# An attention stage: the sinks' product as one fp32r matmul of high and low parts, and three casts moved to later steps

## The chip, the cores and the metric

The kernel runs on one core of one Trainium2 chip. The metric is the time of one execution on the device, in microseconds (us). Engines are called as in the profile: PE is TensorE (PEld its weight loads), DVE is VectorE, ACT is ScalarE, POOL is GpSimd, SP issues DMAs.

## The reference

Three stages follow each other: attention with sinks and a sliding window, a mixture of experts, and a dense layer with a rational activation. The change touches the first alone. Batch is 2, 8 heads, 768 positions, head size 64, 4 sinks, window 128; everything is float32.

```
scores = scale * q @ k.T
keep   = (key < n_sink) | (0 <= query - key < window)
scores = where(keep, scores, -1e9);  a = exp(scores - max);  a = a / (sum(a) + 1e-9)
out    = a @ v
```

A query tile of 128 rows needs the keys of its own tile, those of the tile before, and the first four keys (the sinks).

## The kernel before

**Groups and steps.** A batch entry and half of its heads (4 heads) is a group: four groups, n = 0 to 3. A group has six query tiles, i = 0 to 5, one per step, so j = 6n + i runs over 24 steps. For each step and head there is a score tile against 256 keys (128 where i is 0), and where i is 2 or more, four sink columns besides, which lie outside the window.

**Types.** fp32r is a reduced form of float32 that TensorE multiplies in one pass; a float32 matmul shows as two records. q and k are split into a high part (rounded to fp32r) and a low part (the rest). The probabilities are transposed and multiplied by v in float32, and so are those of the sinks: the 16 sink probabilities of the four heads (`sink_probs`, 128 x 16) are transposed to 16 x 128 and multiplied by `v_sink` (16 x 264: each head's four rows of v in its own columns, zeros elsewhere, and a column of ones for the row sums).

**The order of the work** is written out by hand, per engine, as a loop over j with lags:

- TensorE, turn j (loop at L339): `transpose(j-2)`, `score(j)` with the sink scores of step j+1, `weigh(j-3)`. A transpose of the sinks' probabilities stands ahead of the eight others (L309) and waits for `sinks_packed`. `weigh` begins with the sink product (L330) and goes on with the matmuls against v (L335).
- ScalarE: `evacuate(j-2)` copies the transposed probabilities out of PSUM (L383), and after them those of the sinks (L385); `exponentials(j-1)` (L393) ends with packing the sink probabilities (L399); then casts of q to fp32r (`high_q`, L362) and the sinks' keys.
- VectorE: `softmax(j-1)` scales and masks the scores (L445) and takes the row maximum (L453); `place_sinks(j)` (L468); `normalise(j-4)` (L475, L477, L480), for which the sink scores and the weighing of a later step wait; then casts of k (`high_k`, L488).
- POOL subtracts the high parts from k (L235) and q (L244), one third of a group at a time.
- SP loads k and q by thirds into one buffer each. A load of the next group waits until the low parts of the same third have been made.

The casts for group n+1 are made in group n, after the steps with i = 1, 3 and 5. So in the first group they stand in turns 2, 4 and 6.

Where an instruction waits, all that is queued behind it on its engine waits too.

Of the kernel before, what the change touches and what calls it, by code (L numbers as in the profile page):

```python
# [7 lines left out]
AX_X = mybir.AxisListType.X  # L8
F32 = mybir.dt.float32
# [37 lines left out]
def attention(nc, z, keep, q, k, v, v_first, w_route, coef, rows_dram, mixed_dram, n_sink, window):  # L47
# [14 lines left out]
    assert n_sink * G <= P and 1 <= window <= P and n_sink >= 1 and z.QT == 2 * THIRDS  # L62

    with ExitStack() as ctx:
# [12 lines left out]
        v_sink = [sb(f"v_sink{g}", [G * n_sink, G, VW]) for g in range(2)]  # L77
        mask = sb("mask", [P, 3, 2 * P])
        probs = [sb(f"probs{i}", [P, G, W]) for i in range(2)]
        sink_probs = [sb(f"sink_probs{i}", [P, G * n_sink]) for i in range(2)]  # L80
        probsT = [sb(f"probsT{i}", [P, G, 2, P]) for i in range(2)]
        sink_probsT = [sb(f"sink_probsT{i}", [G * n_sink, P]) for i in range(2)]
# [16 lines left out]
        sink_probsT_ps = sink_ps[0:G * n_sink, 0:P]  # L99
# [25 lines left out]
        evacuated = sem("evacuated")  # L125
        sink_evac = sem("sink_evac")
        summed = sem("summed")
# [15 lines left out]

        def sink_step(j):

            n, i = place(j)
            return n * SINK_TILES + i - 2

        block = ctx.enter_context(nc.Block())

        @block.sync
        def _(sp):

            for n in range(GROUPS):
# [12 lines left out]
                if n == 0:  # L167
                    sp.wait_ge(zeroed, 7)
                    sp.wait_ge(sink_ones, 4)
# [4 lines left out]
                sp.dma_start(v_sink[g][:, :, 0:z.DH], v_first[b, g]).then_inc(v_loaded[g], 16)  # L174

            sp.dma_start(keep.w_route[:, :, 0:z.E + 1], w_route.rearrange("(k p) c -> p k c", p=P)).then_inc(keep.w_route_loaded, 16)
            sp.dma_start(keep.coef_sb[:], coef.unsqueeze(0).to_broadcast([P, 6])).then_inc(keep.coef_loaded, 16)

            for b in range(z.B):
                sp.wait_ge(normed, 2 * (b + 1) * z.QT)  # L180
                for rows in (rows_dram, mixed_dram):
                    sp.dma_start(rows[b * z.S:(b + 1) * z.S, :].rearrange("(t p) d -> p t d", p=P),
                                 keep.x_tok[:, b * z.QT:(b + 1) * z.QT, :]).then_inc(keep.rows_stored, 16)

        @block.gpsimd
        def _(pool):
# [14 lines left out]
            for g in range(2):  # L201
                pool.memset(v_sink[g][:], 0.0).then_inc(zeroed, 1)
                pool.memset(v_sb[g][:, :, :, z.DH + 1:], 0.0).then_inc(zeroed, 1)
                pool.memset(v_sb[g][:, :, :, z.DH:z.DH + 1], 1.0).then_inc(zeroed, 1)
# [5 lines left out]
            for g in range(2):  # L210

                ones = v_sink[g][:, :, z.DH]
                pool.wait_ge(zeroed, 6)
                pool.wait_ge(ones_ready, 1)
                pool.affine_select(out=ones, in_=keep.ones[0:G * n_sink, 0:G], compare_op=ALU.is_ge, fill=0.0, base=0,
                                   pattern=[[-n_sink, G]], channel_multiplier=1).then_inc(sink_ones, 1)
                pool.wait_ge(sink_ones, 2 * g + 1)
                pool.affine_select(out=ones, in_=ones, compare_op=ALU.is_ge, fill=0.0, base=n_sink - 1,
                                   pattern=[[n_sink, G]], channel_multiplier=-1).then_inc(sink_ones, 1)

# [3 lines left out]
                               pattern=[[-1, P]], channel_multiplier=1).then_inc(ones_ready, 1)  # L224

            for count in range(1, GROUPS * THIRDS):
# [17 lines left out]
                pool.tensor_tensor(q_hi, raw[1][z.DH:, p], q_hi.bitcast(F32), ALU.subtract).then_inc(q_low_ready, 1)  # L244

        @block.tensor
        def _(pe):
# [49 lines left out]
            def transpose(j):  # L297
                n, i = place(j)
                lo, hi = cols(i)
                pe.wait_ge(exped, G * (j + 1))  # L300
                if j >= 1:

                    pe.wait_ge(evacuated, 2 * j)
                if i >= 2:
                    pe.wait_ge(sinks_packed, sink_step(j) + 1)
                    if sink_step(j) > 0:

                        pe.wait_ge(sink_evac, sink_step(j))
                    pe.transpose(sink_probsT_ps, sink_probs[j % 2][:], keep.ident[:])  # L309
                for h in range(G):  # L310
                    for side in range(lo // P, 2):
                        mm = pe.transpose(probsT_ps[:, h, side, :], probs[j % 2][:, h, side * P:(side + 1) * P], keep.ident[:])
                    if h % 2 == 1:
                        mm.then_inc(transposed, 1)

            def weigh(j):
# [10 lines left out]
                if i >= 2:  # L327
                    pe.wait_ge(sink_evac, sink_step(j) + 1)
# [10 lines left out]
            for j in range(STEPS + LAG_O):  # L339
# [3 lines left out]
                if j < STEPS:  # L343
                    score(j)
                if j >= LAG_O:
# [3 lines left out]
        def _(act):  # L349
# [24 lines left out]
            def evacuate(j):  # L374
# [5 lines left out]
                for half in range(2):  # L380
                    heads = slice(half * G // 2, (half + 1) * G // 2)
                    act.wait_ge(transposed, 2 * j + half + 1)
                    act.activation(probsT[j % 2][:, heads, side:, :], probsT_ps[:, heads, side:, :], ACT.Copy).then_inc(evacuated, 1)  # L383
                if i >= 2:
                    act.activation(sink_probsT[j % 2][:], sink_probsT_ps, ACT.Copy).then_inc(sink_evac, 1)  # L385

            def exponentials(j):
# [6 lines left out]
                if i >= 2:  # L394

                    act.wait_ge(exped, G * (j + 1))
                    if j >= 2:
                        act.wait_ge(transposed, 2 * (j - 1))
                    act.activation(sink_probs[j % 2][:].rearrange("p (h n) -> p h n", h=G), probs[j % 2][:, :, 2 * P:W], ACT.Copy).then_inc(sinks_packed, 1)  # L399
# [6 lines left out]
            for j in range(STEPS + LAG_T):  # L406
                if 0 <= j - LAG_T < STEPS:
                    evacuate(j - LAG_T)
                if 0 <= j - 1 < STEPS:
                    exponentials(j - 1)  # L410
                    n, i = place(j - 1)
# [3 lines left out]
                    if n + 1 < GROUPS:  # L415
                        if i % 2 == 1:
                            high_q((n + 1) * THIRDS + i // 2)
                        if i == 4:
                            sink_keys(n + 1)

        @block.vector
        def _(dve):

            c = third(0)
# [29 lines left out]

            def place_sinks(j):
# [6 lines left out]
                if i >= 4:  # L462

                    dve.wait_ge(sinks_packed, sink_step(j) - 1)
                elif sink_step(j) > 0:

                    dve.wait_ge(sinks_packed, n * SINK_TILES)
# [22 lines left out]
            for j in range(STEPS + 1 + LAG_O):  # L490
                if 0 <= j - 1 < STEPS:
                    softmax(j - 1)
                if j == 1:
                    low_q(1)
                if j < STEPS and place(j)[1] >= 2:
# [1103 lines left out]
```

## Time and profile before

| | us |
|---|---|
| median of 3 runs | 573.92 |
| lowest and highest | 572.84 to 578.25 |
| the profiled execution's own time | 569.62 |
| its span, first to last instruction | 567.2 |

The busy times over the span are PE 542.3 (96%), DVE 397.1 (70%), ACT 316.6 (56%) and POOL 275.2 (49%). Read the profile by stage: attention reaches to about 121 us, the mixture to about 285, the dense layer to the end. The views used below are the timeline (instructions in order of time, neighbours of one line merged; in square brackets how long the engine sat idle before, and what ended it), the stretches (busy time of each engine between two times), and the groups of instructions by line. A duration merged over several instructions is the time from the first start to the last end.

### The profile page before, as it was taken

How to read it: one execution, taken by the hardware profiler on the slowest of the kernel's cores; microseconds unless marked ns; L12 is line 12 of the kernel's file. 1: busy time of each engine (PE TensorE's matmuls, PEld its weight loads, DVE VectorE, ACT ScalarE, POOL GpSimd, SP SyncE). 2: the span in 40 equal slices, each digit the busy share in tenths (PEclk: the TensorE clock that was granted, in tenths of full speed). 3: DMA queues.
4: the chain of work that ended last, by engine and by line, in shares of the span. 5: the costliest groups of instructions: out<-in, count | busy, mean ns of one | idle time of the engine just before them, and what ended most of it. 6: DMA issues, size and time to landing. Idle time of an engine off the chain costs nothing. (4 is left out here: it accounts for less than half of the span.)

```text
span 567.2 us, 9107 instructions
## 1 busy us (share of the span) xinstructions
PE 542.3 (96%) x3198; PEld 471.5 (83%) x3199; DVE 397.1 (70%) x419; ACT 316.6 (56%) x558; POOL 275.2 (49%) x232
## 2 busy tenths in 40 slices
PE   8899999989889999999599999999999999999997
PEld 8889999878879999999487888888888888888885
DVE  4978786613615356666419998988888988888885
ACT  6867686616024144655137777557565556665653
POOL 7946552000221111110008998876766676767662
PEclk9999999969999999999989999999999999999999
DMA  9946290039839499997241122001000000100001
GB/s 291 316 175 177 105 277 6 2 135 368 313 106 296 161 324 382 397 396 286 67 149 31 44 82 86 20 1 75 18 20 0 1 1 2 74 1 0 1 1 74
DMA packets 41255, 74.59 MB, mean 131 GB/s; under 512 B 15727, under 2 KB 15727, under 8 KB 41216
## 3 DMA queue, kind: packets, MB, share of 16 engines
q1 hardware_dynamic: 38048, 65.11, 32.8%
q10 hardware_dynamic: 1728, 5.24, 3.0%
q0 software_dynamic: 1440, 3.73, 2.0%
q8 instruction: 23, 0.38, 0.3%
q14 instruction: 16, 0.13, 0.1%
HBM read 63.26 MB, written 11.80 MB: 132 GB/s over the span
## 5 line engine op out<-in xcount | busy, mean ns | idle before, releaser
L1497 DVE RECIPROCAL den<-den 128x512 f32<-128x512 f32 x48 | 160.9, 3351 | 31.2 <-POOL den L1299 31.2
L1299 POOL TENSOR_TENSOR den<-den,side 128x512 f32<-128x512 f32 x47 | 61.0, 1298 | 73.1 <-ACT den L1423 73.1
L1350 PE MATMUL moe_h_ps<-x_hi,work 128*128 128x512 f32 x376 | 94.2, 393 | 0.2 <-ACT x_hi L1404 0.2
L1350 PEld LDWEIGHTS moe_h_ps<-x_hi,work 128*128 128x128 f32 x376 | 70.6, 188 | 16.7 <-ACT x_hi L1404 0.4
L906 PEld LDWEIGHTS logits_ps<-x_tok,w_sb 128*128 128x128 f32 x576 | 65.6, 192 | 1.8 <-issue 1.1
L906 PE MATMUL logits_ps<-x_tok,w_sb 128*128 128x128 f32 x576 | 65.9, 275 | 0.9 <-ACT x_tok L949 0.9
L1301 POOL TENSOR_TENSOR g<-g,square 128x512 f32<-128x512 f32 x48 | 62.5, 1302 | 5.1 <-ACT g L1428 5.1
L1417 ACT ACTIVATE square<-moe_h_ps 128x512 f32<-128x512 f32 x47 | 28.1, 597 | 61.5 <-PE moe_h_ps L1350 61.5
L1291 POOL TENSOR_TENSOR g_lo<-g,g_hi 128x512 fp32r<-128x512 f32 x47 | 60.9, 1296 | 0.1
L1369 PE MATMUL o_ps<-w_out_hi,g_hi 128*128 128x512 f32 x144 | 58.0, 403 | 0.3 <-ACT g_hi L1445 0.3
L1370 PE MATMUL o_ps<-w_out_lo,g_hi 128*128 128x512 f32 x144 | 56.7, 394 | 0.0
L547 DVE TENSOR_TENSOR w_lo<-w_raw,w_hi 128x1024 fp32r<-128x1024 f32 x32 | 37.9, 1220 | 25.2 <-ACT w_hi L538 25.2
L1350 PE MATMUL moe_h_ps<-x_lo,work 128*128 128x512 f32 x188 | 50.2, 389 | 0.0
L1445 ACT ACTIVATE g_hi<-g 128x512 fp32r<-128x512 f32 x48 | 30.5, 636 | 28.8 <-DVE g L1502 21.9
L335 PEld LDWEIGHTS out_ps<-v_sb,probsT 128*128 128x128 f32 x336 | 39.3, 192 | 5.2 <-issue 4.5
L335 PE MATMUL out_ps<-v_sb,probsT 128*128 128x66 f32 x336 | 42.3, 278 | 0.0
L1350 PEld LDWEIGHTS moe_h_ps<-x_lo,work 128*128 128x128 f32 x188 | 35.3, 188 | 7.3
L538 ACT ACTIVATE w_hi<-w_raw 128x1024 fp32r<-128x1024 f32 x32 | 31.6, 1046 | 17.1 <-PE route_xT_ps L919 14.2
L1363 PE MATMUL o_ps<-w_out_hi,g_lo 128*128 128x512 f32 x144 | 41.0, 396 | 0.0
L393 ACT ACTIVATE probs<-probs,neg_max 128x260 f32<-128x260 f32 (+2 forms) x96 | 39.1, 480 | 1.7 <-DVE neg_max L453 1.7
L517 POOL DMA_INDIRECT xs<-rows_dram,slot_token x9 | 9.4, 1045 | 63.1 <-DVE x_tok L1093 49.2
L235 POOL TENSOR_TENSOR work<-k_raw,work 128x1024 fp32r<-128x1024 f32 x11 | 26.0, 2365 | 27.8 <-DVE work L488 24.5
(185 smaller groups left out, 1040.9 us busy)
## 6 DMA issues: line engine op xcount, KB each, us to landing
w_raw<-in_w SPq DMA_DIRECT2D x32, 512.0 KB, 7.7
w_sb<-in_w SPq DMA_DIRECT2D x8, 2048.0 KB, 12.2
k_raw<-in_k SPq DMA_DIRECT2D x12, 512.0 KB, 4.4
q_raw<-in_q SPq DMA_DIRECT2D x12, 512.0 KB, 4.5
x_tok<-in_w_in ACTq DMA_DIRECT2D x8, 512.0 KB, 6.4
v_sb<-in_v SPq DMA_DIRECT2D x4, 768.0 KB, 6.3
rows_dram<-x_tok SPq DMA_DIRECT2D x2, 1536.0 KB, 6.0
mixed_dram<-x_tok SPq DMA_DIRECT2D x2, 1536.0 KB, 10.8
```

What stands on the lines that cost most here:

```text
L335: mm = pe.matmul(sums_ps[:, h, :], probsT[j % 2][:, h, side, :], v_sb[g][:, i - 1 + side, h, :], start=i < 2 and side == (1 if i == 0 else ...
L393: act.activation(row, row, ACT.Exp, bias=neg_max[j % 2][:, h:h + 1], scale=1.0).then_inc(exped, 1)
L547: nc.vector.tensor_tensor(keep.w2_lo[:, f, :], keep.w2_raw[:, f, :], keep.w2_hi[:, f, :].bitcast(F32), ALU.subtract).then_inc(keep.w2_lo_r ...
L906: mm = pe.matmul(h_ps[:, f, :], w1_sb[par][:, k, f * P:(f + 1) * P], xT[:, k, :], start=k == 0, stop=k == z.KD - 1)
L1291: pool.tensor_tensor(g_lo[c % 2][:], g[c % DEEP][:], g_hi[c % 2][:].bitcast(F32), ALU.subtract).then_inc(g_lo_ready, 1)
L1299: pool.tensor_tensor(den[d][:], den[d][:], side[c % 2][:], ALU.add).then_inc(den_ready, 1)
L1301: pool.tensor_tensor(g[d][:], g[d][:], square[c % 2][:], ALU.mult).then_inc(num2_ready, 1)
L1350: mm = pe.matmul(bank(n), w[:, k, f], x[:, k, :], start=part == 0 and k == 0, stop=part == len(parts) - 1 and k == z.KD - 1)
L1363: return pe.matmul(o_ps[i][:], g_lo[c % 2][:, tok(i)], w_high(c), start=False, stop=c == C - 1)
L1369: pe.matmul(o_ps[i][:], g_hi[c % 2][:, tok(i)], w_high(c), start=c == 0, stop=False)
L1370: pe.matmul(o_ps[i][:], g_hi[c % 2][:, tok(i)], w_low(c), start=False, stop=False)
L1497: nc.vector.reciprocal(den[d][:], den[d][:]).then_inc(inv_ready, 1)
```

## The change

It has two parts.

**The sink product.** The sink probabilities are kept as high and low parts, each twice, side by side: 64 columns in the order (v high or low, probability high or low, head, sink). Rows of v come four times, two blocks as high and two as low part. One fp32r matmul of 64 rows then adds all four products, where a float32 one had 16 rows. For this ScalarE's packing writes the high part (twice, 32 columns) and VectorE a new low part (`low_sinks`, 32 columns). The sinks' transpose goes behind the scores in TensorE's turn, and its copy out of PSUM behind the exponentials on ScalarE. POOL splits v's sink rows once per group, after its last subtraction for that group (`split_v_sink`), and no longer makes the ones; VectorE makes them at the start. The array of v's sink rows is four times as long.

**The casts.** Those of k and q for the second group come after steps 3, 4 and 5 of the first group, instead of 1, 3 and 5, and the sinks' keys after step 5 instead of 4. The other groups keep their places.

```diff
+        def turn_of(n, i):
+            third_of = {3: 0, 4: 1, 5: 2} if n == 0 else {1: 0, 3: 1, 5: 2}
+            return third_of.get(i) if n + 1 < GROUPS else None
+        def sink_parts(j, low):
+            both = sink_probs[j % 2][:].rearrange("p (v w h n) -> p v w h n", v=2, w=2, h=G)
+            return both[:, :, 1 if low else 0]
+        def sink_weights(j):
+            return probs[j % 2][:, :, 2 * P:W].unsqueeze(1).to_broadcast([P, 2, G, n_sink])
...
+            def split_v_sink(n):
...
+                pool.wait_ge(v_loaded[g], 32 * (b + 1))
...
+                pool.tensor_scalar(v_sink[g][:], v_first_raw[g][:], 1.0, None, ALU.mult).then_inc(v_sink_high, 1)
+                pool.wait_ge(v_sink_high, n + 1)
+                pool.tensor_tensor(v_sink[g][low], v_first_raw[g][low], v_sink[g][low].bitcast(F32), ALU.subtract).then_inc(v_sink_ready, 1)
...
-                    pe.wait_ge(sinks_packed, sink_step(j) + 1)
...
-                    pe.transpose(sink_probsT_ps, sink_probs[j % 2][:], keep.ident[:])
...
+            def transpose_sinks(j):
+                    pe.wait_ge(sinks_low, sink_step(j) + 1)
...
+                    pe.transpose(sink_probsT_ps, sink_probs[j % 2][:].bitcast(F32), keep.ident[:]).then_inc(sinks_turned, 1)
...
                 if j < STEPS:
                     score(j)
+                if 0 <= j - LAG_T < STEPS:
+                    transpose_sinks(j - LAG_T)
                 if j >= LAG_O:
                     weigh(j - LAG_O)
...
+            def evacuate_sinks(j):
+                    act.wait_ge(sinks_turned, sink_step(j) + 1)
                     act.activation(sink_probsT[j % 2][:], sink_probsT_ps, ACT.Copy).then_inc(sink_evac, 1)
...
+            def low_sinks(j):
+                dve.wait_ge(sinks_packed, sink_step(j) + 1)
+                nc.vector.tensor_tensor(sink_parts(j, True), sink_weights(j), sink_parts(j, False).bitcast(F32), ALU.subtract).then_inc(sinks_low, 1)
...
-                    if i % 2 == 1 and n + 1 < GROUPS:
-                        high_k((n + 1) * THIRDS + i // 2)
+                    if turn_of(n, i) is not None:
+                        high_k((n + 1) * THIRDS + turn_of(n, i))
```

## Rows read from the trace of the kernel before

**Rows 1.** Stretches: us, busy us (instructions) per engine, granted clock, DMA share, GB/s
```profile
0.00:121.60 121.60, 114.47 (x890) 106.12 (x891) 83.80 (x149) 83.16 (x197) 57.47 (x46) 0.98 0.50 157
...
74.05:100.12 26.07, 25.47 (x208) 23.74 (x208) 19.65 (x37) 18.68 (x47) 9.47 (x4) 1.00 0.46 144
```

**Rows 2.** Timeline of TensorE's weight loads in turn 17: start us, us, instruction
```profile
78.22 0.90 PEld L312 LDWEIGHTS probsT_ps<-ident,probs 128*128 128x128 f32 x8
79.09 1.02 PEld L275 LDWEIGHTS scores_ps<-work,early 128*128 128x128 f32 x8
80.24 0.29 PEld L330 LDWEIGHTS out_ps<-v_sink,sink_probsT 16*128 16x128 f32 x2
80.88 1.86 PEld L335 LDWEIGHTS out_ps<-v_sb,probsT 128*128 128x128 f32 x16 [0.34 <-issue]
82.60 0.14 PEld L309 LDWEIGHTS sink_ps<-ident,sink_probs 128*16 128x16 f32 x1
```

**Rows 3.** Groups of instructions by line: the placing of the sinks' scores
```profile
L468 DVE TENSOR_REDUCE probs<-out_ps 128x16 f32<-128x32 f32 x16 | 2.9, 184 | 2.6 <-PE out_ps L335 2.6
```

**Rows 4.** Timeline of turn 15 and the start of turn 16
```profile
70.08 0.91 PEld L312 LDWEIGHTS probsT_ps<-ident,probs 128*128 128x128 f32 x8
70.89 1.08 ACT L383 ACTIVATE probsT<-probsT_ps 128x512 f32<-128x512 f32 x2 [1.36 <-PE probsT_ps L312]
71.86 1.71 ACT L393 ACTIVATE probs<-probs,neg_max 128x260 f32<-128x260 f32 x4
73.61 0.21 ACT L399 ACTIVATE sink_probs<-probs 128x16 f32<-128x16 f32 x1
74.05 0.09 PEld L309 LDWEIGHTS sink_ps<-ident,sink_probs 128*16 128x16 f32 x1 [0.71 <-ACT probs L393]
```

**Rows 5.** Timeline of the first group, turns 2 to 4
```profile
16.00 0.69 DVE L488 CAST work<-k_raw 128x1024 fp32r<-128x1024 f32 x1 [0.97 <-DMA k_raw<-in_k]
16.86 0.91 PEld L312 LDWEIGHTS probsT_ps<-ident,probs 128*128 128x128 f32 x8
17.28 1.06 ACT L362 ACTIVATE q_split<-q_raw 128x1024 fp32r<-128x1024 f32 x1 [0.61 <-DMA q_raw<-in_q]
18.25 1.06 ACT L383 ACTIVATE probsT<-probsT_ps 128x512 f32<-128x512 f32 x2
21.27 0.09 PEld L309 LDWEIGHTS sink_ps<-ident,sink_probs 128*16 128x16 f32 x1 [0.49 <-ACT probs L393]
```

**Rows 6.** Timeline, instructions of VectorE and POOL that overlap, and a wait
```profile
5.24 1.23 DVE L426 TENSOR_TENSOR work<-k_raw,work 128x1024 fp32r<-128x1024 f32 x1 [5.09 <-ACT work L354]
5.37 1.14 POOL L218 TENSOR_SCALAR_AFFINE_SELECT v_sink<-v_sink 16x4 f32<-16x4 f32 x1
21.61 2.37 POOL L244 TENSOR_TENSOR q_split<-q_raw,q_split 64x1024 fp32r<-64x1024 f32 x1
22.46 2.07 DVE L488 CAST work<-k_raw 128x1024 fp32r<-128x1024 f32 x1
27.40 0.42 DVE L480 TENSOR_TENSOR x_tok<-out_ps,row_inv 128x256 f32<-128x256 f32 x1
27.88 0.29 PEld L330 LDWEIGHTS out_ps<-v_sink,sink_probsT 16*128 16x128 f32 x2 [0.56 <-DVE x_tok L480]
```

**Rows 7.** Timeline of turn 16, VectorE and POOL after a cast
```profile
76.21 1.23 DVE L445 SCALAR_TENSOR_TENSOR probs<-scores_ps,mask 128x1024 f32<-128x1024 f32 x1
76.30 2.37 POOL L235 TENSOR_TENSOR work<-k_raw,work 128x1024 fp32r<-128x1024 f32 x1 [3.67 <-DVE work L488]
78.67 0.18 DVE L468 TENSOR_REDUCE probs<-out_ps 128x16 f32<-128x32 f32 x1
78.98 2.38 POOL L244 TENSOR_TENSOR q_split<-q_raw,q_split 64x1024 fp32r<-64x1024 f32 x1 [0.32 <-ACT q_split L362]
```

**Rows 8.** Last weighing of attention: a stretch, and weight loads in the timeline
```profile
117.00:118.00 1.00, 1.00 (x7) 0.81 (x5) 0.46 (x2) 0.00 (x0) 0.00 (x0) 0.69 0.00 0
...
117.19 3.34 PEld L335 LDWEIGHTS scores_ps<-v_sb,probsT 128*128 128x128 f32 x16 [0.34 <-issue]
```

More of the change, by code:

```diff
@@ L8 @@
 AX_X = mybir.AxisListType.X
+AX_XY = mybir.AxisListType.XY
 F32 = mybir.dt.float32
@@ L61, in attention @@
     W = 2 * P + n_sink
-    assert n_sink * G <= P and 1 <= window <= P and n_sink >= 1 and z.QT == 2 * THIRDS
+    assert 2 * n_sink * G == P // 4 and 1 <= window <= P and n_sink >= 1 and z.QT == 2 * THIRDS
     with ExitStack() as ctx:
@@ L76, in attention @@
         v_sb = [sb(f"v_sb{g}", [P, z.QT, G, VW]) for g in range(2)]
-        v_sink = [sb(f"v_sink{g}", [G * n_sink, G, VW]) for g in range(2)]
+        SINKS = G * n_sink
+        v_first_raw = [sb(f"v_first_raw{g}", [4 * SINKS, G, VW]) for g in range(2)]
+        v_sink = [sb(f"v_sink{g}", [4 * SINKS, G, VW], F32R) for g in range(2)]
         mask = sb("mask", [P, 3, 2 * P])
         probs = [sb(f"probs{i}", [P, G, W]) for i in range(2)]
-        sink_probs = [sb(f"sink_probs{i}", [P, G * n_sink]) for i in range(2)]
+        sink_probs = [sb(f"sink_probs{i}", [P, 4 * SINKS], F32R) for i in range(2)]
         probsT = [sb(f"probsT{i}", [P, G, 2, P]) for i in range(2)]
-        sink_probsT = [sb(f"sink_probsT{i}", [G * n_sink, P]) for i in range(2)]
+        sink_probsT = [sb(f"sink_probsT{i}", [4 * SINKS, P], F32R) for i in range(2)]
         neg_max = [sb(f"neg_max{i}", [P, G]) for i in range(2)]
@@ L208, in _ @@
             pool.memset(mask[:, 1, 0:n_sink], 0.0).then_inc(masks_ready, 1)
[L210 to L219, printed above, removed]
             pool.memset(keep.w_route[:], 0.0).then_inc(zeroed, 1)
@@ L314, in transpose @@
                         mm.then_inc(transposed, 1)
+            def transpose_sinks(j):
+                _, i = place(j)
+                if i >= 2:
+                    pe.wait_ge(sinks_low, sink_step(j) + 1)
+                    if sink_step(j) > 0:
+                        pe.wait_ge(sink_evac, sink_step(j))
+                    pe.transpose(sink_probsT_ps, sink_probs[j % 2][:].bitcast(F32), keep.ident[:]).then_inc(sinks_turned, 1)
             def weigh(j):
@@ L414, in _ @@
                         high_q(2)
[L415 to L419, printed above, removed]
+                    if turn_of(n, i) is not None:
+                        high_q((n + 1) * THIRDS + turn_of(n, i))
+                    if n + 1 < GROUPS and i == (5 if n == 0 else 4):
+                        sink_keys(n + 1)
         @block.vector
         def _(dve):
+            dve.wait_ge(ident_ready, 1)
+            for g in range(2):
+                dve.wait_ge(zeroed, 3 * (g + 1))
+                nc.vector.tensor_reduce(v_first_raw[g][:, :, z.DH], keep.ident[0:4 * SINKS, 0:4 * SINKS].rearrange("p (w h n) -> p h w n", w=4, h=G),
+                                        AX_XY, ALU.add).then_inc(sink_ones, 1)
             c = third(0)
@@ L494, in _ @@
                     low_q(1)
+                if 0 <= j - LAG_T < STEPS and place(j - LAG_T)[1] >= 2:
+                    low_sinks(j - LAG_T)
                 if j < STEPS and place(j)[1] >= 2:
@@ L500, in _ @@
                     n, i = place(j - 1)
-                    if i % 2 == 1 and n + 1 < GROUPS:
-                        high_k((n + 1) * THIRDS + i // 2)
+                    if turn_of(n, i) is not None:
+                        high_k((n + 1) * THIRDS + turn_of(n, i))
 class Kept:
```

48 lines of the change are left out of this document (33 added, 15 removed).

## The prediction, made before the changed kernel was run

> **What bounds the kernel now.** I read the page first: TensorE is busy 96% of the span, but that is a mean over three stages, and the change lies wholly in the first, attention, which ends at about 121 us. Then the stretch of one steady group (six steps): TensorE busy 25.47 of 26.07 us at the full granted clock, against 19.65 for VectorE and 18.68 for ScalarE [rows 1]. So in the steady groups each microsecond taken from TensorE is worth nearly a microsecond, until another engine is about 4 us per step long.
>
> I call TensorE's loop pass j "turn j": transposes of step j-2, scores of step j, weighing of step j-3. The timeline of turn 17 shows its sequence: transposes, scores, sink product, 16 value matmuls, next turn [rows 2]. The sink product holds TensorE from 80.24 to 80.88, 0.64 us. There is no idle time but 0.34 us of the weight loader, inside those 0.64.
>
> Turn 15 is the other kind: it has no sink product, and the next turn starts only after a wait. The transposes at 70.08 release the first evacuation at 70.89, the exponentials behind it on ScalarE start at 71.86 and end at 73.57, the packing of the sinks runs to 73.82, and the next turn starts at 74.05 [rows 4]. This ring (transposes, evacuation, exponentials, transposes) takes 3.97 us; without the packing it would take about 3.7. No turn that waits for it can be shorter.
>
> In the first group the cast of k in turn 2 waits 0.97 us for its DMA and that of q 0.61 us, so that evacuation 1 starts at 18.25, though its transposes began at 16.86; turn 4 starts at 21.27 [rows 5].
>
> **The change part by part.** *The product.* 16 matmuls leave TensorE at 0.64 us each. For the new one I have two bounds: eight fp32r matmuls of 256 columns take 1.02 us, 0.13 each [rows 2], and the old product's 0.64 would be the price if nothing were won. I take 0.14 (same type, 264 columns): 0.50 less in each of 16, **-8.0 us**, as far as TensorE stays the one waited for. The new stationary tile has the same 128 columns, and the sinks' transpose keeps its moving columns; I take both at no change.
>
> *Packing off the ring.* The transposes of the probabilities no longer wait for the packing. In turns 10, 16 and 22 (one per group) and in turn 25 about 0.25 us each [rows 4], **-1.0**.
>
> *Casts out of turn 2.* Both waits for DMA go. Evacuation 1 can follow its transposes by 0.81 us as in [rows 4], at 17.67; exponentials 2 from 18.64 to 20.35; turn 4 starts near 20.55 instead of 21.27, **-0.7**. SP's queue: the second group's raw loads are issued as before; those of the third wait for POOL's subtractions, which end up to 5 us later, but these tiles are needed from turn 8 on, over 10 us after. The larger rows of v's sinks are 64 KB in a queue of 512 KB loads: nothing.
>
> *New work.* The low part on VectorE has 32 columns, like the placing of sinks, at 0.18 us, of which about 0.1 shows between starts [rows 3, 7]. ScalarE's packing and evacuation keep their count and go behind the exponentials. POOL gets two instructions of 264 columns per group; at the subtraction's 2.37 us for 1024 columns [rows 7] that is 0.6 each, after its last subtraction of a group, with the product that needs them at least two turns off.
>
> What is late next is VectorE's normalisation, which now stands behind the low part, and on which TensorE's sink scores or weighing wait. In a shortened steady turn, the maximum of the step before ends some 0.7 us after the turn's start, the low part, placing and normalisation take 1.1, and TensorE wants the result at about 1.9: slack of 0 to 0.3. I charge **+0.2** for turns 16 and 22, where it just touches, and **+0.5** for turn 24, whose weighing comes early.
>
> *Casts in turns 4, 5, 6.* The trace shows that VectorE's cast and POOL exclude each other: 0.68 us alone, 2.07 when it began inside POOL's subtraction, and its end lies 0.55 after that one's end. The next sink product waited for the normalisation, 0.56 us at the weight loader [rows 6]. That loss goes (**-0.4**). But three casts now follow each other at about 4 us, while each starts 2 x 2.37 us of POOL's work: the second and third casts will both fall into the q subtraction of the one before and be held by 1 to 1.6 us. I walked it: turn 4 from 20.55, sink scores wait 0.2 for normalisation 0; cast 4 is held to 28.6 in turn 5; the maximum of step 5 then ends near 31.1, and the weighing in turn 6 starts 0.8 late; cast 5 is held to 34.05, and the sink scores of turn 7 start 0.6 late. Sum **+1.6**.
>
> *The low part against POOL.* One more exclusion stands in [rows 6]: POOL's tiny select started at 5.37 and took 1.14 us, until VectorE's subtraction of two SBUF tensors (5.24 to 6.47) had ended. The low part is such a subtraction too. After a cast in a full step it comes 2.46 us after the cast's end (maximum and placing, 76.21 to 78.67), and POOL's k subtraction ends at that same moment (76.30 + 2.37), with 0.31 us to the next one [rows 7], about 0.15 after the change. I take it that it slips in there. In turn 7 the step before is a half one, the low part comes 1.1 us early and is held to the subtraction's end: **+1.15**. In turns 13 and 19 the same hold is covered by slack.
>
> The Trainium skill, GPSIMD Engine Reference, section Specifications, says that POOL's SBUF interfaces are shared with VectorE, with contention from instructions in a two-port mode or with two SBUF inputs. By it the sum keeps the +1.15; without it, it would be 1.15 better; the select's row agrees with it.
>
> **Sum:** -8.0 - 1.0 - 0.7 + 0.2 + 0.5 - 0.4 + 1.6 + 1.15 = -6.65. What follows attention starts at its end and moves with it. The last weighing already ran at the lower of the two clock levels, 3.34 instead of 1.86 us [rows 2, 8]; I leave it there. If the clock held for it, 1.5 more would be won; if the weighing before it also fell, 1.5 less.
>
> The profiled execution took 569.62 us (567.2 span and 2.4 around it), which is 4.3 below the median of the runs, 573.92. I take the sum off the median: **567.3**.
>
> **Rivals.** *A: the product is not cheaper.* A mix of fp32r with fp32 in one accumulation, or 264 columns, might cost what two passes did. Against: scores in fp32r run at 0.13 between fp32 transposes [rows 2]. Then 8.0 us are missing, 575.3 by the sum; but of the 3.45 us of waits charged above some 3.0 would vanish behind the longer product: 572.3. Chance 0.08. It also stands for the change not doing what it says.
>
> *B: VectorE takes TensorE's place.* If normalisation is later by 0.3 us than walked, each of some 14 turns loses about that: 4.2 less, 571.5. For: the slack is 0 to 0.3, and VectorE has about 3.5 us of work per step with the low part, 4.2 with a cast. Against: its mean, 19.65 + 0.5 in 24 us [rows 1], leaves room. Chance 0.22.
>
> *C: POOL wins the gap (the slower side).* If POOL's q subtraction starts before the waiting low part each time, that is held a further 2.37 us, and with it normalisation. In turns 5, 6, 7, 11, 13, 17 and 19 TensorE then waits about 2.2 us: 7 x 2.2 - 6.65 = +8.75, 582.7. It decides from the fourth such turn on. For: 0.15 us is little, and the arrival agrees with the subtraction's end only to some hundredths. Against: in [rows 6] VectorE's instruction at 5.24 got in between two of POOL's. Chance 0.10.
>
> *D: the clock falls earlier.* The fall at 117 us came in weighings with little between them [rows 8]; the change shortens what lies between. Half clock for one weighing per group would cost 4 x 1.5: 573.3. Against: the clock is 1.00 in all of a steady group, waits included [rows 1]. Chance 0.05.
>
> **How the numbers follow.** Forecast 0.55, A 0.08, B 0.22, C 0.10, D 0.05. Forecast's own range: 6.65 plus 1.5 (clock) plus 1.15 (no hold) gives 564.6; with 1.5 lost and 1 us more of waits 569.8. Runs scatter by about 2 us around their median, so 562.8 below; above, the range takes in A, B and D and leaves out C: 574.0. A measurement of this kernel can tell about 1% (5.7 us, below 568.2) from no change. Of the forecast's 0.55 some 0.46 lies below that; with B's better half (0.06) faster is 0.52; slower is C and what little A and D reach, 0.10; within 1% 0.38.
>
> **What would show it.** Right: one sink product per step, its value matmuls starting 0.1 to 0.2 us behind it; turn 16 starting without the packing as its releaser; two casts near 2 us and one near 0.7 in the first group; the low part starting within 0.1 us of the end of POOL's k subtraction; end of attention near 114. Wrong: a sink product near 0.6 (A); TensorE waiting for x_tok in most turns (B); low parts that last 2 us or start after POOL's q subtraction (C); a granted clock under 1.00 before the last two weighings (D). A longer routing stage, or gathers that don't move with attention's end, would also make it wrong, since I move them at no cost.

## The result, and the profile after

The changed kernel takes **565.97 us** (median of 4 runs, 564.11 to 566.47), the kernel before 573.62 beside it: a ratio of 0.9865, 95% interval 0.9827 to 0.9904, or 7.65 us less. The forecast was 567.3. Ratios here and below leave out runs more than 1.5% above the fastest of their kernel; medians and ranges are of all runs.

The two profiled executions differ by only 3.3 us: 569.62 and 566.32, spans of 567.2 and 564.6. Attention gives all of the 2.6 us between the spans: its last `x_tok` (the normalised output of a step) starts at 118.48 us, at 121.17 before, and the first gather of the mixture at 151.67, at 154.27 before. Starts of turns in the timeline split that (first weight load for the transposes of the probabilities):

| turn | before | after |
|---|---|---|
| 4 | 21.30 | 20.38 |
| 7 | 34.75 | 34.34 |
| 8 | 39.48 | 41.20 |
| 10 | 48.00 | 49.67 |
| 16 | 74.08 | 74.70 |
| 22 | 100.16 | 99.74 |
| 25 | 112.91 | 112.29 |
| last `x_tok` | 121.17 | 118.48 |

Up to turn 10 the changed kernel loses 1.67 us, from there to turn 25 it wins 2.29, and behind that 2.07.

The steady group after, in stretches with columns as in [rows 1]:

```profile
49.67:74.70 25.03, 24.46 (x204) 23.16 (x204) 21.05 (x42) 19.74 (x49) 15.84 (x8) 1.00 0.57 162
74.70:99.74 25.04, 24.45 (x204) 23.15 (x204) 20.57 (x41) 18.79 (x48) 11.10 (x6) 1.00 0.51 156
```

A group takes 25.03 us, 1.04 less than in [rows 1], with TensorE busy for the same share of it, and VectorE busy 0.9 to 1.4 us more. A wait in turn 16 and the product of turn 17, in the timeline of TensorE's matmuls, answer to [rows 2] (L328 are the sinks' scores, L351 is the sinks' transpose, L369 the product, L374 the matmuls against v):

```profile
77.17 0.58 PE L328 MATMUL out_ps<-k_sink,early 128*128 128x8 f32 x4 [0.42 <-DVE x_tok L539]
...
81.30 0.27 PE L351 MATMUL sink_ps<-ident,sink_probs 128*64 128x128 f32 x1
81.50 0.39 PE L369 MATMUL out_ps<-v_sink,sink_probsT 64*128 64x264 f32 x1
81.82 2.00 PE L374 MATMUL out_ps<-v_sb,probsT 128*128 128x66 f32 x16
```

The product stands once and holds TensorE from 81.50 to 81.82: **0.32 us**, half the old 0.64, not the 0.14 of the forecast. And the sinks' scores of turn 16 wait 0.42 us for `x_tok`. VectorE and POOL around it, timeline:

```profile
77.70 2.37 POOL L267 TENSOR_TENSOR work<-k_raw,work 128x1024 fp32r<-128x1024 f32 x1 [3.62 <-DVE work L547]
80.00 0.18 DVE L512 TENSOR_TENSOR sink_probs<-probs,sink_probs 128x32 fp32r<-128x32 f32 x1
80.21 2.39 POOL L276 TENSOR_TENSOR q_split<-q_raw,q_split 64x1024 fp32r<-64x1024 f32 x1
80.32 0.19 DVE L527 TENSOR_REDUCE probs<-out_ps 128x16 f32<-128x32 f32 x1
```

The low part (L512) slips in between POOL's two subtractions, as forecast, and costs 0.32 us up to the placing (L527), where the forecast had 0.1.

The first group, VectorE, POOL and TensorE's wait in turn 7:

```profile
22.68 0.68 DVE L547 CAST work<-k_raw 128x1024 fp32r<-128x1024 f32 x1
26.01 2.38 POOL L276 TENSOR_TENSOR q_split<-q_raw,q_split 64x1024 fp32r<-64x1024 f32 x1
26.91 2.03 DVE L547 CAST work<-k_raw 128x1024 fp32r<-128x1024 f32 x1
...
31.54 2.35 POOL L276 TENSOR_TENSOR q_split<-q_raw,q_split 64x1024 fp32r<-64x1024 f32 x1
32.16 2.29 DVE L547 CAST work<-k_raw 128x1024 fp32r<-128x1024 f32 x1
34.52 2.38 POOL L267 TENSOR_TENSOR work<-k_raw,work 128x1024 fp32r<-128x1024 f32 x1 [0.63 <-DVE work L547]
35.68 1.27 DVE L512 TENSOR_TENSOR sink_probs<-probs,sink_probs 128x32 fp32r<-128x32 f32 x1
...
37.84 0.58 PE L328 MATMUL out_ps<-k_sink,q_split 128*128 128x8 f32 x4 [1.40 <-DVE x_tok L539]
38.82 2.81 PE L374 MATMUL out_ps<-v_sb,probsT 128*128 128x66 f32 x16
```

One cast takes 0.68 us, the second and third 2.03 and 2.29, until POOL's q subtraction has ended; the low part of turn 7 is held 1.27. All that was forecast. What follows was not: the 16 value matmuls take 2.81 us instead of 2.00. Stretches of the same time, columns as above:

```profile
37.00:38.00 1.00, 0.17 (x2) 0.20 (x2) 0.93 (x4) 0.39 (x2) 0.96 (x1) 1.00 0.11 41
...
39.00:40.00 1.00, 1.00 (x10) 1.00 (x10) 1.00 (x1) 0.00 (x0) 0.81 (x2) 0.91 0.51 205
40.00:41.00 1.00, 1.00 (x7) 1.00 (x6) 0.07 (x1) 0.00 (x0) 0.92 (x2) 0.50 0.58 111
```

TensorE idles between 36 and 38, and its granted clock then reads 0.50 from 40 to 43 us (1.2 instead of 2.4 GHz). At the end it is the other way round: the last weighing, 3.34 us at the lower level in [rows 8], runs at the full clock.

```profile
116.03 1.86 PEld L374 LDWEIGHTS scores_ps<-v_sb,probsT 128*128 128x128 f32 x16
```

### The profile page after: what moved, and what is told of

Same layout as the page of the kernel before. It is cut to its first block and busy times, and to the rows that moved or that the text cites. A ratio compares the mean times of both kernels' runs of the same rounds, so it can differ in the third digit from the quotient of the medians.

```text
span 564.6 us, 9102 instructions
## 1 busy us (share of the span) xinstructions
PE 536.9 (95%) x3182; PEld 467.8 (83%) x3183; DVE 402.9 (71%) x437; ACT 317.5 (56%) x558; POOL 278.4 (49%) x236
## 3 DMA queue, kind: packets, MB, share of 16 engines
q1 hardware_dynamic: 38816, 65.30, 33.6%
## 5 line engine op out<-in xcount | busy, mean ns | idle before, releaser
L374 PE MATMUL out_ps<-v_sb,probsT 128*128 128x66 f32 x336 | 42.7, 280 | 0.0
L374 PEld LDWEIGHTS out_ps<-v_sb,probsT 128*128 128x128 f32 x336 | 40.1, 195 | 2.0
```

Source lines behind the costliest of these rows:

```text
L374: mm = pe.matmul(sums_ps[:, h, :], probsT[j % 2][:, h, side, :], v_sb[g][:, i - 1 + side, h, :], start=i < 2 and side == (1 if i == 0 else ...
```

## Experiments: why the runs gained more than the two traces

Theory 1: the profiled execution of before, 569.62 against a median of 573.92, met shorter waits where the casts stood than the typical run does. Theory 2: the profiled executions are typical, and the rest lies behind attention or in scatter.

**The kernel before once more** (no edit).

> The unchanged kernel, looked at again. The profiled execution of before took 569.62 us while its timed runs took 572.84 to 578.25; the two profiled executions (before and changed) differ by only 3.3 us, the medians by 7.65. Theory 1: the profiled execution of before was a short one, and a second look shows about 572 to 574 us, with some stretch of attention or routing at the lower clock or with longer waits that the first did not have. Theory 2: the first look is typical of what a profile takes; the second shows 569 to 570 us and the timed runs are longer for a reason that no profile shows.

It took 573.23 us (569.85 to 577.16, ratio 1.0012, 0.9974 to 1.0049), 572.01 in its profile. Timeline of the casts in turn 2:

```profile
15.38 2.36 POOL L244 TENSOR_TENSOR early<-q_raw,early 64x1024 fp32r<-64x1024 f32 x1 [0.17 <-POOL work L235]
16.72 1.57 DVE L488 CAST work<-k_raw 128x1024 fp32r<-128x1024 f32 x1 [1.56 <-DMA k_raw<-in_k]
17.98 1.06 ACT L362 ACTIVATE q_split<-q_raw 128x1024 fp32r<-128x1024 f32 x1 [1.17 <-DMA q_raw<-in_q]
20.99 0.58 PE L294 MATMUL out_ps<-k_sink,early 128*128 128x8 f32 x4 [1.90 <-DVE probs L468]
```

The same subtraction of POOL and the same sinks' scores in the first trace of before:

```profile
16.05 2.90 POOL L244 TENSOR_TENSOR early<-q_raw,early 64x1024 fp32r<-64x1024 f32 x1 [0.17 <-POOL work L235]
...
19.40 0.58 PE L294 MATMUL out_ps<-k_sink,early 128*128 128x8 f32 x4 [0.44 <-DVE probs L468]
```

The stretches behind them in the second trace:

```profile
20.00:22.00 2.00, 1.01 (x9) 1.04 (x10) 1.97 (x3) 1.23 (x4) 1.86 (x2) 1.00 1.00 379
...
24.00:26.00 2.00, 2.00 (x11) 2.00 (x10) 0.74 (x2) 1.59 (x4) 1.18 (x1) 0.50 1.24 206
```

The waits for DMA are 1.56 and 1.17 us where [rows 5] had 0.97 and 0.61. In the first trace the cast began at 16.00, 0.05 us ahead of POOL's q subtraction, and POOL was the one held (2.90 us instead of 2.36); here POOL was first, and the cast is held (1.57 us instead of 0.69). The sinks' scores then wait 1.90 us instead of 0.44, and TensorE's clock falls to 0.50. Turn 5 starts at 28.46 instead of 25.44.

Theory 1 is borne out for the first group, where this trace loses 2.5 us up to turn 10, but that is not its whole surplus of 3.1 us in span. Its last weighing ran at the full clock (1.86 us, where [rows 8] have 3.34), and from the last `x_tok` to the end it took 2.0 us more than the first, in work that is the same: theory 2 holds in part as well. Of 63 more runs of before, the 13 with a mean granted clock of 0.987 or above have a median of 570.38 us, the 21 with 0.977 or below one of 574.33. So longer runs have more time at the lower clock; where it falls in them, these runs don't tell. This second trace had 0.987 itself, and the first 0.985.

**Each part alone.** The product with the casts back at steps 1, 3, 5, and the kernel before with the new cast steps:

```diff
-            third_of = {3: 0, 4: 1, 5: 2} if n == 0 else {1: 0, 3: 1, 5: 2}
+            third_of = {1: 0, 3: 1, 5: 2}
...
```

> The changed kernel with the casts back after steps 1, 3 and 5 of the first group. In the trace of the changed kernel turn 9 starts at 46.13 us, in that of before at 44.00, although four sink products by then are 0.3 us shorter each. Theory: the moved casts cost the first group some 3 us (POOL holds two casts and one low part, TensorE waits 1.4 us in turn 7 and its clock falls to half from about 40 to 43 us); so this kernel is about 3 us faster than the changed one, 562 to 564 us, turn 9 starts near 43, and no clock under 1.00 before the last weighings. Rival: the moved casts bring what was forecast (0.7 us at turn 4 and more), and this kernel is 0 to 2 us slower than the changed one.

> The kernel before with the casts of the second group moved to steps 3, 4 and 5 of the first, and the float32 sink product kept. Theory: turn 4 starts 0.9 us earlier than before, and then two casts are held by POOL (about 2 us each instead of 0.7), so that turn 9 starts 0 to 1.5 us later than the 44.00 of before; 573 to 575.5 us. There is no low part here, so TensorE's long wait in turn 7 and the fall of the clock at 40 us should be missing or small. Rival: without the low part the moved casts are a gain of 1 us or more, 572.5 us or less.

The product alone: 570.22 us, ratio 0.9939 (0.9903 to 0.9975), 2.7 less than before by the medians. The casts alone: 568.87, ratio 0.9922 (0.9888 to 0.9957), 4.1 less. The intervals overlap, so which part is the larger is not shown. But the casts, for which the forecast had a loss of 0.5 (-0.7 - 0.4 + 1.6), are a gain, and my expectations for both kernels fell; that of the casts went to the rival. With the product alone, the cast in turn 2 and the low part, timeline:

```profile
16.88 1.52 DVE L547 CAST work<-k_raw 128x1024 fp32r<-128x1024 f32 x1 [2.18 <-DMA k_raw<-in_k]
23.33 1.61 DVE L512 TENSOR_TENSOR sink_probs<-probs,sink_probs 128x32 fp32r<-128x32 f32 x1
```

A stretch of it:

```profile
30.00:32.00 2.00, 2.00 (x11) 2.00 (x11) 0.86 (x4) 0.31 (x1) 1.54 (x1) 0.50 0.88 260
```

The wait for DMA is 2.18 us, the low part is held 1.61, and the clock stays at 0.50 from 24 to 32 us; turn 6 starts at 36.13, at 30.36 before. With the casts alone none of the moved casts waits for a DMA, and the clock is 1.00 from 20 to 36 us, though the second and third cast are held to 2.32 and 2.39 us. Its stretch in which the others lost their clock:

```profile
24.00:28.00 4.00, 4.00 (x33) 3.52 (x32) 3.84 (x7) 3.86 (x10) 3.79 (x2) 1.00 0.90 204
```

The five traces side by side, in us, by the same starts of turns:

| trace | turn 3 to turn 10 | turn 10 to last `x_tok` | last `x_tok` to the end |
|---|---|---|---|
| before | 31.1 | 73.2 | 446.1 |
| before once more | 33.6 | 71.6 | 448.1 |
| product alone | 35.8 | 68.8 | 447.0 |
| casts alone | 30.8 | 71.6 | 448.8 |
| changed | 32.8 | 68.8 | 446.1 |

Behind turn 10 the product gives 2.8 us wherever the casts stand, and the casts give nothing; the 73.2 holds the slow last weighing of [rows 8], which no other trace has. Up to turn 10 the three traces with a cast in turn 2 differ by 4.7 us. The traces with the casts at steps 3, 4 and 5 and with nothing done twice, those of the sections below included, lie at 30.8 to 31.3 us, and that of the changed kernel alone at 32.8. From mean to mean, the casts are worth some 2 of the 4.1 us, as an estimate. The last column differs by 2.7 us without any change there, so single traces can't say where the rest lies.

## Experiments: the lower clock in the first group

**Fillers where TensorE idles**, into an unused part of a bank in turn 7, ahead of the wait for `x_tok`:

```diff
+                    if j == 7:
+                        keep_warm(pe, keep, sink_ps[:, P:2 * P], 5)
                     if j >= 4:
                         pe.wait_ge(normed, j - 3)
```

> The changed kernel with five 128x128 fp32 matmuls into an unused part of a bank in turn 7, between the scores and the wait for x_tok, where TensorE idles 1.40 us at 37.8 us in the changed kernel and its granted clock then reads 0.50 from 40 to 43 us. Theory (the idle time takes the clock): the granted clock stays at 0.9 or above from 39 to 44 us, turn 8 takes 4.4 to 4.6 us instead of 4.93, the value matmuls of turn 7 1.86 us instead of 2.62, and turn 10 starts 1.2 to 2.0 us earlier (at 47.7 to 48.5 instead of 49.67); the time is 1 to 2 us below the changed kernel, 564 to 565. Rival (the lower clock there has another cause, or comes in some runs only): the clock falls as before, and the five matmuls cost up to 0.1 us.

TensorE in turn 7, timeline (L575 are the fillers, a float32 matmul showing as two records):

```profile
35.94 1.28 PE L575 MATMUL sink_ps<-ident 128*128 128x128 f32 x10
37.41 0.61 PE L330 MATMUL out_ps<-k_sink,q_split 128*128 128x8 f32 x4 [0.20 <-DVE x_tok L541]
38.43 2.00 PE L376 MATMUL out_ps<-v_sb,probsT 128*128 128x66 f32 x16
```

The stretch in which the clock was low in the changed kernel:

```profile
40.00:41.00 1.00, 1.00 (x11) 1.00 (x11) 0.44 (x3) 0.25 (x1) 0.86 (x2) 1.00 0.91 254
```

The low part is held 1.27 us as before, but the clock stays at 1.00; the value matmuls take 2.00 us, turn 8 4.01 instead of 4.93, and turn 10 starts at 47.70: 1.97 earlier, 0.33 of it present already in turn 7.

This looks like the theory, but it does not show it. The kernel with spare products of the next section is the changed kernel up to turn 20, without fillers, and its trace has the same gap in turn 7 and keeps its clock:

```profile
37.18 0.58 PE L328 MATMUL out_ps<-k_sink,q_split 128*128 128x8 f32 x4 [1.40 <-DVE x_tok L553]
```

```profile
40.00:41.00 1.00, 1.00 (x11) 1.00 (x11) 0.67 (x4) 0.52 (x2) 0.61 (x1) 1.00 0.78 250
```

Its turns 7 to 9 take 13.75 us, against 15.33 in the changed kernel's trace and 13.69 with the fillers. So the fall in turn 7 cost 1.6 us in the one trace that has it, and that the fillers kept it away is not shown. The runs, 566.53 us (0.9825 to 0.9900), are not below the changed kernel's. In the other kernels below, where the product was moved, its wait moved or the product doubled, the clock fell at 33 to 37 us, behind the first gap at 30 to 32, and not at 40. There the fall cost little: turns 3 to 9 take 31.1 to 31.6 us, with TensorE's wait for `x_tok` in turn 7 shorter for it. Whether the clock falls, and behind which gap, differs between executions of nearly the same kernel.

**The casts after steps 2, 4 and 6**, a turn between each two, and the same with three such fillers in turn 10:

```diff
-            third_of = {3: 0, 4: 1, 5: 2} if n == 0 else {1: 0, 3: 1, 5: 2}
-            return third_of.get(i) if n + 1 < GROUPS else None
+            cast_of = {2: 3, 4: 4, 6: 5, 7: 6, 9: 7, 11: 8, 13: 9, 15: 10, 17: 11}
+            return cast_of.get(n * z.QT + i)
...
```

> The changed kernel with the second group's three casts of k and q behind the masking of steps 2, 4 and 6 instead of 3, 4 and 5; the later groups keep theirs. Between two casts there is a turn more, so POOL's subtractions (2.0 to 2.4 us each) have ended before the next cast asks for the same memory ports, and no cast but the first is in a turn with a late DMA. Theory (the remaining loss in the first group is the casts and the low part held by POOL's subtractions, 2.03 and 2.29 us instead of 0.68 and 1.27 instead of 0.18, and the lower clock that follows the idle time at 37.8): the casts take under 1.2 us each, the clock doesn't fall at 40 us, turn 9 starts at 43.5 to 44.2 instead of 46.13, and the time is 2 to 3 us below the changed kernel, 563 to 564. Rival (the cast in step 2 waits for its DMA again, as in the kernel before): a wait of 0.5 to 1.5 us on the DMA of k in turn 3, turn 4 starts 0.5 to 1 us later, and the time is within 1 us of the changed kernel's.

> The changed kernel with the second group's casts behind steps 2, 4 and 6, and three 128x128 fp32 matmuls into an unused part of a bank in turn 10, ahead of its wait for x_tok: with the casts alone TensorE idled 0.90 us there at 49.36 us, its granted clock read 0.50 from 52 to 55 us, and turn 11 took 5.78 us instead of 4.17. Theory (idle time, filled with matmuls, leaves the clock up): the granted clock stays at 0.9 or above from 50 to 56 us, turn 11 takes 4.1 to 4.3 us, turn 16 starts at 71.5 to 72.5 (74.70 in the changed kernel), and the time is 1 to 3 us below the changed kernel's, 563 to 565. Rival (the lower clock comes with the length of the wait, not with the idle engine): turn 11 stays above 5 us, and the time is that of the casts alone, 565 to 566.5.

Without fillers the second cast takes 0.68 us again, turn 9 starts at 42.88 instead of 46.13, and turn 10 at 46.43. But then a cast follows in the next step too and is held to 1.48 us, POOL's subtractions for it hold the low part of turn 10 to 0.66 us, the sinks' scores there wait 0.90 us for `x_tok`, and the fall comes behind that (stretch 52 to 54 us). In the trace with the fillers it does not:

```profile
52.00:54.00 2.00, 2.00 (x11) 2.00 (x10) 1.24 (x6) 0.99 (x2) 1.86 (x2) 0.50 0.77 270
```

```profile
52.00:54.00 2.00, 2.00 (x17) 1.67 (x15) 1.60 (x7) 1.93 (x5) 1.86 (x2) 1.00 0.82 266
```

Turn 11 takes 5.78 us without and 4.19 with them, in one trace each. The times are 566.23 us (0.9816 to 0.9901) and **563.88** (0.9819 to 0.9912). The last is the lowest median of all, 9.7 below its runs of before, but its ratio is 0.9865, the changed kernel's own: that it beats it is not shown.

## Experiments: what the product costs, and what the low part could cost

**Spare products**, in sets of eight into an unused part of a bank in turn 20:

```diff
+                if j == 20:
+                    for _ in range(8):
+                        pe.matmul(spare, probsT_1, rows, start=True, stop=True)
...
```

> The changed kernel with five sets of eight spare matmuls after the weighing of turn 20, results unused: the sink product's own operands (64 rows, 264 columns); the same with 256 columns; 128 rows of q against 264 columns of k; the same with 256; and the product's operands again with a wait that is already met behind each. In the kernel the value matmuls start 0.32 us behind the product, where 0.14 was forecast. Theory 1 (the wait for the evacuation between the product and the first value matmul keeps the next weight load from being fetched early): the first four sets go at 0.12 to 0.14 us each and the last at about 0.3. Theory 2 (264 columns or 64 rows are slow in themselves): the sets with 264 columns, or those with 64 rows, go at 0.25 to 0.32 each, with or without the wait.

```profile
94.16 1.23 PE L392 MATMUL sink_ps<-v_sink,sink_probsT 64*128 64x264 f32 x8
95.23 0.39 PE L394 MATMUL sink_ps<-v_sink,sink_probsT 64*128 64x256 f32 x2
```

Eight take 1.07 us, 0.134 each, and sets with 256 columns, 128 rows or a wait behind each take 0.13 to 0.14 too. So the 0.14 of the forecast is right in a row of eight, and the 0.32 is what one alone costs. (The one run of this kernel took 573.97 us.) Three places were tried for it: the wait behind it moved ahead of it, the product ahead of the sinks' transpose (next to other fp32r work), and the product between two fp32r groups, the scores and the sinks' scores. In the last, the sinks' scores start their own accumulation in the same bank between the product and the values, and the output is no longer the reference's; that the one is the cause of the other was not looked into. Its instructions are the same, so it serves for the timing alone.

```diff
+                    pe.wait_ge(evacuated, 2 * j + 1)
                     pe.matmul(sums_ps, sink_probsT[j % 2][:], v_sink[g][:], ...
...
```

> The changed kernel with the wait for the evacuated first half, which stands between the product and the first value matmul, moved ahead of the product; order and instructions are the same. Theory (the change from fp32r to fp32 costs the 0.32 us): the first value matmul still starts about 0.32 us after the product, and the time is within 1 us of the changed kernel's, 565 to 567. Rival (the wait between them holds the loading of the next weights until the product has ended): the gap comes down to about 0.14 us, 16 x 0.18 = 2.9 us, and the time to about 563.

> The changed kernel with the product (64 rows x 264 columns, fp32r) issued ahead of the next sinks' transpose instead of behind it, so that it follows the sinks' scores, which are fp32r too, and the change from fp32r to fp32 comes once in a turn instead of twice. In the changed kernel the first value matmul follows the product 0.32 us after it; spare sets of eight of the same product cost 0.134 us each. Theory (what is lost is at the change of type): transposes, product and values together lose one change of type, about 0.15 to 0.2 us in each of 16 turns, so turns 10 to 16 together start 0.9 to 1.2 us earlier and the time is 2 to 3 us below the changed kernel, 563 to 564. Rival (the 0.32 is what the product costs wherever it stands, by the wait for the evacuated half that stands behind it or by its own fill and drain): the product shows about 0.3 us up to the next instruction here too, and the time is within 1 us of the changed kernel's.

> The changed kernel with the product put between the scores and the sinks' scores (fp32r before it and behind it) in the six turns 7, 8, 13, 14, 19 and 20, which have all three; it waits there for the same x_tok as the sinks' scores did. Theory (what the lone product pays above 0.134 us is the loading of fp32 weights behind an fp32r product, which starts only when the product has ended): in turns 13, 14, 19 and 20 the sinks' scores start 0.13 to 0.17 us after the product, and these turns take 0.15 to 0.2 us less than the changed kernel's 4.57, 4.01, 4.57 and 4.00. Rival (it pays for its own weight load, which starts with it): 0.3 us to the sinks' scores, and the turns are as long as before within 0.05 us.

One pair of lines from each, in this order (product and what follows it):

```profile
104.33 0.39 PE L370 MATMUL out_ps<-v_sink,sink_probsT 64*128 64x264 f32 x1
104.65 2.00 PE L375 MATMUL out_ps<-v_sb,probsT 128*128 128x66 f32 x16
```

```profile
104.22 0.38 PE L369 MATMUL out_ps<-v_sink,sink_probsT 64*128 64x264 f32 x1
104.54 0.30 PE L351 MATMUL sink_ps<-ident,sink_probs 128*64 128x128 f32 x1
```

```profile
63.15 0.38 PE L361 MATMUL out_ps<-v_sink,sink_probsT 64*128 64x264 f32 x1
63.46 0.61 PE L330 MATMUL out_ps<-k_sink,early 128*128 128x8 f32 x4
```

It is 0.31 to 0.32 us everywhere. Neither the wait nor the change of type is the cause; my theory for the second and third fell. (With the product first a group takes 24.76 us, 0.27 less than 25.03, where 0.9 to 1.2 had been expected.) The times were 566.24 us (0.9829 to 0.9922), 568.48 (0.9841 to 0.9935) and, in one run, 566.06: none told apart from the changed kernel.

**The product twice:**

```diff
                     pe.matmul(sums_ps, sink_probsT[j % 2][:], v_sink[g][:], start=True, ...
+                    pe.matmul(sums_ps, sink_probsT[j % 2][:], v_sink[g][:], start=True, ...
```

> The changed kernel with the product issued twice (the second overwrites the first with the same values). In the changed kernel the instruction after the product starts 0.32 us after it, wherever it stood; in sets of eight one costs 0.134. Theory (a lone product pays about 0.18 us once for its own weight load, which starts together with it and not before, and for its end): product to first value matmul becomes 0.32 + 0.13 = 0.45 us, turns 13 to 15 are 0.1 us longer each, and the time is 1 to 2 us above the changed kernel's, 567 to 568. Rival (each fp32r product of this kind takes 0.32 us by itself when it doesn't follow six others): 0.64 us, the saving is gone, and the time is 4 to 5 us above, 570 to 571.

```profile
80.80 0.39 PE L369 MATMUL out_ps<-v_sink,sink_probsT 64*128 64x264 f32 x1
81.03 0.28 PE L370 MATMUL out_ps<-v_sink,sink_probsT 64*128 64x264 f32 x1
81.24 2.00 PE L375 MATMUL out_ps<-v_sb,probsT 128*128 128x66 f32 x16
```

Two take 0.44 us: the second adds 0.12, and about 0.2 us is paid once. Turn 13 takes 4.69 us instead of 4.57; the time is 568.71 (0.9891 to 0.9962). The theory holds as to the size. What the 0.2 us consists of is open: in all these rows the product's weights begin to load only with the product itself, and the next weights when it has ended.

**The low part twice on VectorE:**

```diff
+                dve.wait_ge(low_once, sink_step(j) + 1)
+                nc.vector.tensor_tensor(sink_parts(j, True), sink_weights(j), ...
```

> The changed kernel with VectorE's low part of the sinks' weights (128x32, 0.18 us busy, 0.32 from its start to the placing) done twice in each of the 16 steps. Theory (VectorE's row up to x_tok ends the wait for the sinks' scores in turns 4, 10, 16 and 22, and in the others TensorE ends last): the wait of those turns grows by 0.2 to 0.35 us each, turn 16 takes 4.9 to 5.0 us instead of 4.66, turns 13 to 15 stay within 0.1 us, and the time is 1 to 2 us above the changed kernel's, 567 to 568. Rival (VectorE ends last in every turn by now): 16 x 0.3 = 4.8 us, to 570 to 571.

577.10 us (567.55 to 585.74): 11 above the changed kernel by the medians of all runs. The ratio, 0.9981 (0.9924 to 1.0037), rests on three of the ten runs and puts it some 7 above. Either is beyond both theories. The profiled execution took 585.74, the longest, so its rows count here, not its sum. Timeline of turn 17:

```profile
87.71 2.36 POOL L268 TENSOR_TENSOR work<-k_raw,work 128x1024 fp32r<-128x1024 f32 x1 [3.84 <-DVE work L550]
90.00 0.18 DVE L513 TENSOR_TENSOR sink_probs<-probs,sink_probs 128x32 fp32r<-128x32 f32 x1
90.21 2.37 POOL L277 TENSOR_TENSOR q_split<-q_raw,q_split 64x1024 fp32r<-64x1024 f32 x1
90.22 2.41 DVE L515 TENSOR_TENSOR sink_probs<-probs,sink_probs 128x32 fp32r<-128x32 f32 x1
92.69 0.30 PE L352 MATMUL sink_ps<-ident,sink_probs 128*64 128x128 f32 x1 [1.21 <-DVE sink_probs L515]
```

The first low part still slips in at 90.00. The second is ready at 90.22, 0.01 us after POOL's q subtraction began, and takes 2.41 us instead of 0.18. Turn 17 takes 8.04 us instead of 4.19, 3.4 of it at 0.50 of the clock, from 94 us on. That is rival C's mechanism, made to happen by 0.2 us.

The Trainium skill, Advanced Engine Details and Errata, section Mode Summary, says that VectorE's second SBUF port is shared with GpSimd, so that GpSimd's instructions and VectorE's two-port ones block each other. The rows show such a block for this subtraction, which has two SBUF inputs (in which mode it runs they don't show), and add the size: VectorE waits out POOL's whole instruction, here 2.2 us.

## Why the prediction was right, by its steps

The time was right to 1.3 us, but errors of opposite sign stand behind that, in the product and in the casts. That they cancel is luck, and it shows in the traces: attention's end, forecast near 114, came at 118.9 (118.48 and 0.42 for the last `x_tok`), so the two profiled executions give 2.7 us of the 6.65, and only the medians of the runs bear the total out.

- **The product** was mis-sized: -8.0 forecast, 16 x 0.32 = -5.1 measured. The price was taken from a row of eight [rows 2], and a single product pays 0.2 us more.
- **Packing off the ring** held: turn 15 went from 4.00 us (first transpose to first transpose) to 3.54, turn 21 from 4.00 to 3.55, more than the 0.25 charged.
- **Normalisation behind the low part** was too cheap: +0.2 for turns 16 and 22 together, but turns 10, 16 and 22 grew by 0.5 each, turn 16 from 4.14 to 4.66 us with 0.42 of waiting, as the low part takes 0.32 and not 0.1. The +0.5 for turn 24 was too much: the weight load of its product waits 0.40 us for `x_tok`, where 0.19 is usual without a wait. Of the 2.15 forecast for a group (4 x 0.50 + 0.25 - 0.1), 1.04 came.
- **Casts out of turn 2** held in the traces (turn 4 at 20.38, forecast 20.55), but as a term of the runs' time it was mis-sized. The 0.7 was the wait in the one profiled execution, and I subtracted it from the median of the runs. In two other executions with a cast in turn 2 the wait is longer, the cast is held besides, and time at the lower clock follows (24 to 26 us, 24 to 32). The casts alone are worth 4.1 us in the runs (2.5 to 6.4 by the interval), forecast +0.5. The traces show some 2 us of it in the first group; where the rest lies is open.
- **Held casts and the held low part** came as walked: 2.03, 2.29 and 1.27 us, at the places named. Behind the last the clock fell in the profiled execution, which cost 1.6 us more (turns 7 to 9 in 15.33 us, 13.75 in the other trace of the same program). Rival D named the mechanism, but in the weighings, not in the first group.
- **The last weighing** ran at the full clock, the 1.5 us that the forecast left open on the good side. But in its second trace the kernel before ran it at the full clock too, so this is no gain of the change: the 3.34 us of [rows 8] belong to that one execution.
- **Rivals A and C** did not happen: the product is cheaper, and the low part wins the gap before POOL in both steady groups that have casts. C was nearer than 0.10 sounds: 0.2 us. From turn 10 on, TensorE waited for `x_tok` in turns 10, 16 and 22, and some 0.2 us in turn 24: not in most turns, as rival B has it.

By the two single parts, -2.7 and -4.1 make -6.8 of the -7.65; the rest lies within their intervals.

## What to carry to other kernels

Before a sum is taken off a median, see whether the profiled execution stands at that median; a kernel whose stalls and clock differ between runs can gain more from a removed stall than the stall lasts in a good trace. What seems to keep the clock up in one trace needs a second trace without it. Price a single instruction among others of another kind by a row of a single one: a set gives the repeated cost alone. Where VectorE's and POOL's instructions exclude each other, a short instruction is priced by what POOL may be doing when it comes, not by its length.

## What the runs showed of the hardware

- A single fp32r product of 64 rows and 264 columns takes 0.32 us on TensorE, eight in a row 0.134 each; its place, a met wait and the type of its neighbours changed that by 0.01 us at most in the three places tried.
- TensorE's granted clock fell to 0.50 behind single idle times of 0.90 us (before 49.36, casts after 2, 4 and 6), 1.40 (before 37.84, changed kernel), 1.90 (before 20.99, second trace of before) and 2.48 (before 21.11, product alone). It stayed at 1.00 behind 1.12 us (before 23.84, casts after 2, 4 and 6), and behind the very gap of 1.40 us in turn 7 in another execution of the same instructions. So neither the length of a gap nor the program decides alone; what does is open. In the two gaps that were filled it stayed up, in one trace each.
- A subtraction of 128x32 on VectorE takes 0.18 us, or 1.27, 1.61 and 2.41 when POOL subtracts at the time. In two places 0.01 to 0.05 us decided which of two instructions was held: a cast that began at 16.00 held POOL's subtraction at 16.05, and POOL's at 90.21 held VectorE's at 90.22.
- With the casts at the same steps, that in turn 2 waited 0.97, 1.56 and 2.18 us for its DMA in three executions of two kernels.
